# Transposing h, x and y by 64-row halves on two row tiles of TensorE

**Profile.** How to read it: one execution, slowest core, us unless ns; L and a number is a source line. 1 busy time by engine, 2 the same in 40 slices (tenths; PEclk the granted TensorE clock), 3 DMA queues, 4 the chain that set the end, 5 groups by cost and what they waited for, 6 DMA issues and landing times.

```text
span 735.2 us, 14351 instructions
## 1 busy us (share of the span) xinstructions
PE 709.6 (97%) x4552; PEld 617.1 (84%) x4553; DVE 301.9 (41%) x814; ACT 194.0 (26%) x529; POOL 208.9 (28%) x230
## 2 busy tenths in 40 slices
PE   7999999999999999999999699999999999999995
PEld 5777777887788888888888599899998998998994
DVE  4888887845644444444454411212111112112110
ACT  5889897222220000000021212012111111120210
POOL 6565442474260000000063242122222222222221
PEclk9999999999999999999999899999999999999999
DMA  6684341496552100010134310200200101000001
GB/s 174 196 292 155 125 159 35 188 336 183 171 187 71 29 14 29 14 29 14 29 130 144 75 57 1 86 1 1 86 1 14 72 0 69 17 0 29 16 0 44
DMA packets 29032, 60.15 MB, mean 82 GB/s; under 512 B 7873, under 2 KB 8385, under 8 KB 28993
## 3 DMA queue, kind: packets, MB, share of 16 engines
q1 hardware_dynamic: 20448, 34.82, 15.0%
q10 hardware_dynamic: 5632, 15.34, 6.1%
q0 software_dynamic: 2912, 9.48, 3.4%
HBM read 44.12 MB, written 11.57 MB: 76 GB/s over the span
## 4 chain that ended last, share of the span: by engine, by line
PE 89%; ACT 5%; DVE 2%; issue 2%; DMA 1%; DVEq 0%; SPq 0%; POOL 0%; ACTq 0%; POOLq 0%
PE bank4and L1145 5%; PE bank4and L1147 5%; PE bank4and L1146 5%; PE bank0and L1420 5%; PE bank6and L1147 5%; PE bank6and L1145 5%; PE bank0and L1422 5%; PE bank6and L1146 5%; PE bank0and L1421 5%; PE bank2and L1420 5%; PE bank2and L1422 5%; PE bank2and L1421 5%; PE bank0and L1145 4%; PE bank0and L1147 4%; PE bank0and L1146 4%; PE bank6and L1194 4%
## 5 line engine op out<-in xcount | busy, mean ns | idle before, releaser
L547 POOL TENSOR_TENSOR wall<-stage,wall 128x2048 fp32r<-128x2048 f32 (+1 forms) x10 | 45.9, 4595 | 206.3 <-ACT wall L736 153.9
L1119 DVE TENSOR_TENSOR ab_sb<-a_sb,bank2and 128x384 f32<-128x384 f32 x48 | 26.6, 555 | 178.4 <-PE bank2and L1422 178.4
L570 POOL TENSOR_TENSOR abT_lo<-ab_sb,abT_hi 128x384 fp32r<-128x384 f32 x48 | 48.6, 1013 | 147.3 <-ACT abT_hi L761 147.3
L626 ACT ACTIVATE prob<-neg_s,neg_max 128x256 f32<-128x256 f32 (+2 forms) x160 | 74.2, 470 | 3.3 <-DVE neg_max L846 3.3
L757 ACT ACTIVATE a_sb<-bank0and 128x384 f32<-128x384 f32 x48 | 23.6, 492 | 178.5 <-PE bank0and L1422 178.5
L1420 PE MATMUL bank0and<-yT_hi,wall 128*128 128x384 f32 x192 | 65.1, 339 | 4.3 <-issue 4.3
L1422 PE MATMUL bank0and<-yT_hi,wall 128*128 128x384 f32 x192 | 64.9, 338 | 0.0
L1421 PE MATMUL bank0and<-yT_lo,wall 128*128 128x384 f32 x192 | 64.9, 338 | 0.0
L1420 PE MATMUL bank2and<-yT_hi,wall 128*128 128x384 f32 x192 | 64.6, 336 | 0.0
L1422 PE MATMUL bank2and<-yT_hi,wall 128*128 128x384 f32 x192 | 64.5, 336 | 0.0
L1421 PE MATMUL bank2and<-yT_lo,wall 128*128 128x384 f32 x192 | 64.5, 336 | 0.0
(11 more groups left out here) (227 smaller groups left out, 1443.8 us busy)
## 6 DMA issues: line engine op xcount, KB each, us to landing
stage<-in_moe_w ACTq DMA_DIRECT2D x12, 1024.0 KB, 5.6
x_cur<-x_sorted SPq DMA_DIRECT2D x28, 256.0 KB, 2.8
v_sb<-in_v SPq DMA_DIRECT2D x16, 320.0 KB, 4.4
qT<-in_q SPq DMA_DIRECT2D x14, 320.0 KB, 3.0
kT<-in_k SPq DMA_DIRECT2D x14, 320.0 KB, 3.6
row_landed<-in_moe_w SPq DMA_DIRECT2D x8, 512.0 KB, 4.9
y_cur<-y_sb SPq DMA_DIRECT2D x5, 768.0 KB, 3.6
wout_sb<-in_moe_w_out SPq DMA_DIRECT2D x4, 512.0 KB, 6.2
```

The source lines that it names most:

```text
L547: return pool.tensor_tensor(wall[:, ds(lo_at, CH)], stage[j % 2], wall[:, ds(hi_at, CH)].bitcast(F32), ALU.subtract)
L570: pool.tensor_tensor(abT_lo[:, f, :], ab_sb[f % 2], abT_hi[:, f, :].bitcast(F32), ALU.subtract).then_inc(ab_lo_done, 1)
L626: act.activation(prob[u][0:rows, 0:nk], neg_s[u % 5][0:rows, 0:nk], ACT.Exp, scale=-1.0, bias=neg_max[0:rows, u:u + 1], accum_out=rowsum[j ...
L1119: dve.tensor_tensor(ab_sb[f % 2], a_sb[f % 2], bank[2 + f % 2][:, 0:BN], ALU.mult).then_inc(ab_ready, 1)
```

**Starting point.**

- time, median of 3 runs: 735.03 us (734.94 to 736.64)
- the profiled execution's own time: 736.98 us
- its span on the core: 735.2 us
- TensorE matmul busy: 709.6 us, 97% of the span
- VectorE busy: 301.9 us, 41%
- ScalarE busy: 194.0 us, 26%
- chain that ended last: TensorE's share: 89%
- transposes of h (L1324): 152, eight in each of 19 steps
- transposes of x (L1298): 84, four in each of 21 groups
- transposes of y (L1290): 72, four in each of 18 groups

**Reference program.**

```python
attn_out = _attn_ref(q, k, v)                  # 4 x 8 heads x 576 x 64, causal window of 128
x = attn_out.transpose(0, 2, 1, 3).reshape(2304, 512)
# experts: each token goes to the one of 8 with the largest logit
for e in range(8):
    mask = e_idx == e
    h = np.maximum(x[mask] @ w1[e], 0.0)       # 512 -> 1024
    out[mask] = gate_w[mask, None] * (h @ w2[e])   # 1024 -> 512
# last network
a = out @ m_w1                                 # 512 -> 1024
b = out @ m_w2
return ((a * b) @ m_w3) @ m_wout               # 1024 -> 1024 -> 512
```

**Change tried.** A helper `four_blocks` transposes four 128x128 blocks as eight pieces of 64 rows: rows 0 to 63 go to the first bank of a pair of PSUM banks and rows 64 to 127 to the second, 64 columns for each block. The two pieces of a block use the upper and the lower 64 rows of the array. All groups of h, of y and of x (but for the first two of x) take this form. x no longer lands in bank 4: from its third group on it lands in banks 2 and 3, which it shares with the first half of h, and the second half of h lands in banks 6 and 7. y lands in banks 4 and 5 (the first three tiles in three different pairs). Waits are added where banks are now shared, and the readers take their input through a view over two banks.

```diff
@@ -302,7 +303,15 @@
         def late_bank(g):
 
-            return bank[7] if g == FC - 1 else bank[2 + g % 2]
+            return bank[5] if g == FC - 1 else bank[2 + g % 2]
+
+        def by_half(pair):
+
+            return two_banks(pair)[:, :, 0:4 * HALF].rearrange("p g (c t) -> p c g t", t=HALF)
+
+        def halves(t):
+
+            return t.rearrange("p c (g t) -> p c g t", g=2)
@@ -744,11 +753,10 @@
-            def high_yT(b, banks):
+            def high_yT(b, pairs):
                 for t in range(BT):
                     act.wait_ge(yT_psum, b * BT + t + 1)
-                    act.activation(yT_hi[:, :, t * P:(t + 1) * P], banks[t].rearrange("p (c q) -> p c q", c=KC),
-                                   ACT.Copy).then_inc(yT_hi_done, 1)
+                    act.activation(halves(yT_hi[:, :, t * P:(t + 1) * P]), by_half(pairs[t]), ACT.Copy).then_inc(yT_hi_done, 1)
...
@@ -1027,10 +1035,13 @@
             def split_x(s):
                 dve.wait_ge(sx_psum, s + 1)
-                flat = bank[4].rearrange("p (c q) -> p c q", c=KC)
-                dve.tensor_copy(sx_hi, flat).then_inc(sx_hi_done, 1)
+                if isinstance(s, int) and s < 2:
+                    landed, hi, lo = bank[4].rearrange("p (c q) -> p c q", c=KC), sx_hi, sx_lo
+                else:
+                    landed, hi, lo = by_half(1), halves(sx_hi), halves(sx_lo)
+                dve.tensor_copy(hi, landed).then_inc(sx_hi_done, 1)
                 dve.wait_ge(sx_hi_done, s + 1)
-                dve.tensor_tensor(sx_lo, flat, sx_hi.bitcast(F32), ALU.subtract).then_inc(sx_ready, 1)
+                dve.tensor_tensor(lo, landed, hi.bitcast(F32), ALU.subtract).then_inc(sx_ready, 1)
@@ -1042,10 +1053,10 @@
                 for n in range(2):
                     dve.wait_ge(hT_psum, s * 2 + n + 1)
                     past_wait(dve)
-                    dve.tensor_copy(hT_hi[:, n * 4:n * 4 + 4, :], bank[2 + n].rearrange("p (c q) -> p c q", c=4)).then_inc(hT_hi_done, 1)
+                    hi, lo = [halves(t[:, n * 4:n * 4 + 4, :]) for t in (hT_hi, hT_lo)]
+                    dve.tensor_copy(hi, by_half(1 + 2 * n)).then_inc(hT_hi_done, 1)
                     dve.wait_ge(hT_hi_done, s * 2 + n + 1)
-                    dve.tensor_tensor(hT_lo[:, n * 4:n * 4 + 4, :], bank[2 + n].rearrange("p (c q) -> p c q", c=4),
-                                      hT_hi[:, n * 4:n * 4 + 4, :].bitcast(F32), ALU.subtract).then_inc(hT_ready, 1)
+                    dve.tensor_tensor(lo, by_half(1 + 2 * n), hi.bitcast(F32), ALU.subtract).then_inc(hT_ready, 1)
...
@@ -1284,18 +1295,28 @@
-            def transpose_y_tile(t, src, dst):
-
-                for n in range(KC):
-                    ins = pe.transpose(dst[:, n * P:(n + 1) * P], src[:, t * DM + n * P:t * DM + (n + 1) * P], ident)
-                ins.then_inc(yT_psum, 1)
+            def four_blocks(pair, src):
+
+                for n in range(4):
+                    ins = half_transposes([bank[2 * pair + g][:, n * HALF:(n + 1) * HALF] for g in range(2)],
+                                          src[:, n * P:(n + 1) * P], 2)
+                return ins
+
+            def transpose_y_tile(t, src, pair):
+
+                four_blocks(pair, src[:, t * DM:(t + 1) * DM]).then_inc(yT_psum, 1)
 
             def transpose_sx(s, j, half):
                 pe.wait_ge(x_ld[j], (half + 1) * 16)
                 need(pe, sx_ready, s)
-                for n in range(KC):
-                    ins = pe.transpose(bank[4][:, n * P:(n + 1) * P], x_cur[j][:, n * P:(n + 1) * P], ident)
+                if isinstance(s, int) and s < 2:
+                    for n in range(KC):
+                        ins = pe.transpose(bank[4][:, n * P:(n + 1) * P], x_cur[j][:, n * P:(n + 1) * P], ident)
+                else:
+                    pe.wait_ge(hT_ready, s * 2 - 3)
+                    past_wait(pe)
+                    ins = four_blocks(1, x_cur[j])
                 ins.then_inc(sx_psum, 1)
@@ -1318,17 +1339,18 @@
             def transpose_h(s):
                 pe.wait_ge(h_ready, s + 1)
+                pe.wait_ge(sx_ready, s + 2)
+                past_wait(pe)
                 for half in range(2):
-                    for n in range(4):
-                        at = (half * 4 + n) * P
-                        ins = pe.transpose(bank[2 + half][:, n * P:(n + 1) * P], h_sb[:, at:at + P], ident)
-                    ins.then_inc(hT_psum, 1)
+                    four_blocks(1 + 2 * half, h_sb[:, half * 512:(half + 1) * 512]).then_inc(hT_psum, 1)
 
             def second_product(s):
...
                 need(pe, y_added, s)
+                if isinstance(s, int) and s == 0:
+                    pe.wait_ge(late_ready, FC)
@@ -1431,10 +1454,10 @@
                 for t in range(BT):
                     if not is_last:
-                        if t >= 2:
-                            pe.wait_ge(yT_ready, (b + 1) * BT + t - 1)
+                        if t >= 1:
+                            pe.wait_ge(yT_ready, (b + 1) * BT + t)
                             past_wait(pe)
-                        transpose_y_tile(t, y_cur, bank[4 + t % 2])
+                        transpose_y_tile(t, y_cur, 2)
```

More of the change, by code:

```diff
@@ L57, in attention_moe_kernel @@
     CB = QT * B
+    FIRST_Y = (3, 0, 1)
     scale = 1.0 / float(D) ** 0.5
@@ L771, in final_block @@
                 if not is_last:
-                    high_yT(b + 1, (bank[4], bank[5], bank[4]))
-            high_yT(0, (bank[6], bank[7], bank[4]))
+                    high_yT(b + 1, (2, 2, 2))
+            high_yT(0, FIRST_Y)
             high_w34()
@@ L1105, in _, with low_yT @@
                     maybe_two_steps(it)
-            def low_yT(b, t, src):
+            def low_yT(b, t, pair):
                 dve.wait_ge(yT_hi_done, b * BT + t + 1)
-                dve.tensor_tensor(yT_lo[:, :, t * P:(t + 1) * P], src.rearrange("p (c q) -> p c q", c=KC),
-                                  yT_hi[:, :, t * P:(t + 1) * P].bitcast(F32), ALU.subtract).then_inc(yT_ready, 1)
+                hi, lo = [halves(y[:, :, t * P:(t + 1) * P]) for y in (yT_hi, yT_lo)]
+                dve.tensor_tensor(lo, by_half(pair), hi.bitcast(F32), ALU.subtract).then_inc(yT_ready, 1)
             def final_block(b, is_first, is_last):
@@ L1121, in final_block @@
                     if not is_last:
-                        low_yT(b + 1, t, bank[4 + t % 2])
+                        low_yT(b + 1, t, 2)
                     dve.wait_ge(o_psum, b * BT + t + 1)
@@ L1128, in _ @@
             for t in range(BT):
-                low_yT(0, t, (bank[6], bank[7], bank[4])[t])
+                low_yT(0, t, FIRST_Y[t])
             final_block(0, True, False)
@@ L1147, in three, with half_transposes @@
                 return pe.matmul(dst, lo, whi, start=False, stop=end)
-            def half_transposes(dst, src, halves):
-                for g in range(halves):
+            def half_transposes(dst, src, count):
+                for g in range(count):
                     rows = slice(g * HALF, (g + 1) * HALF)
@@ L1393, in _, with first_y_tiles @@
                 maybe_two_steps(it)
[L1395 to L1398, removed]
+            def first_y_tiles(rounds):
+                pe.wait_ge(y_added, E + 1)
+                transpose_y_tile(0, y_sb, FIRST_Y[0])
+                pe.wait_ge(sx_ready, rounds + 2)
+                pe.wait_ge(y_added, E + 2)
+                for t in range(1, BT):
+                    transpose_y_tile(t, y_sb, FIRST_Y[t])
             with pe.If(steps < LIKELY + 1):
-                pe.wait_ge(sx_ready, LIKELY + 2)
-                pe.wait_ge(y_added, E + 2)
-                transpose_y_tile(2, y_sb, bank[4])
+                first_y_tiles(LIKELY)
                 no_steps(ROUNDS - LIKELY)
@@ L1406, in _ @@
                     maybe_two_steps(it)
-                pe.wait_ge(sx_ready, ROUNDS + 2)
-                transpose_y_tile(2, y_sb, bank[4])
+                first_y_tiles(ROUNDS)
             def gated(b, is_first):
```

**Effect.** New time over old: 1.0371, so slower.

The changed kernel takes 763.37 us (760.16 to 765.71) against 734.99 us (734.49 to 736.64): a ratio of 1.0371, 95% interval 1.0341 to 1.0401, so slower by 28 us. The profiled execution took 765.71 us, its span 763.9 us.

What follows compares the result with a forecast made beforehand. TensorE was taken to bound the kernel where the change acts, so only its transpose time counted: h 4.2 us less, x and y 1.1 less, together about 5.3, giving 729.8 us, between 726.0 and 733.5.

Steps and rivals of the forecast that it cites:

- the sum: TensorE's transposes in the expert steps: 4.2 us saved on h plus 1.1 on x and y, together about 5.3 us.
- h at 0.22 us less a step: Transposes of h: 16 halves cost 0.50 to 0.64 us in place of 0.80, in 19 steps 4.2 us less.
- x and y at 0.03 less a group: Transposes of x and y: eight halves cost 0.25 to 0.39 us in place of 0.35, in 37 groups 1.1 us less.
- The 0.39 us that I read for eight halves ahead of a 128-row product: Time of eight halves before a 128-row product, read in the attention stage (101.35 to 101.74); taken as nearer to this case.
- the midpoint of 0.25 and 0.39: Price of eight halves of x or y, between 0.25 us before more 64-row work and 0.39 before a 128-row product.
- The new waits, priced at nothing: Waits on the split of x or h that held the shared banks: several microseconds after that split, so no cost.
- TensorE does set the end: Where the change acts, the chain of waits puts 89% of the span on TensorE; VectorE's splits run beneath the products.
- VectorE's reads over two banks: VectorE's reads alternate between two banks but move as many elements; no cost was added for them.
- The way to a slower time that was named: Halves paid at whole length, 0.46 us for eight: x and y lose 0.11, h 0.12, giving 741 us; slower had chance 0.06.

**Why the prediction was wrong.**

The prediction was 729.8 us, a gain of 5.3; the measured time is 763.37 us, a loss of 28.

**Main cause: TensorE's instruction stream, which the sum left out.** The prediction took the product to begin as soon as the transposes are through the array. It begins once its instructions are there, and ahead of them the stream has to read two table values into registers and pass its waits, about 1.8 us from the start of the first read. Before the change that ran unseen: the stream stood some 32 instructions ahead of the array, which were 16 of h (eight weight loads, eight matmuls) and as many of the second product, almost 3 us of work, and the read began at 339.9 us, with the transposes at 342.03. Cutting each transpose in two made h 32 instructions by itself, 0.7 us of work. The stream now got to its reads only when the transposes began (346.3 against 346.21 us), and TensorE stood still for 1.09 us before the first product in 17 steps. Moving the two reads ahead of the transposes, with all else as changed, brought 763.4 down to 743.6 us: some 20 of the 28 us. The same move in the kernel before gained nothing (ratio 0.9986, 0.9960 to 1.0013). With h whole again, x and y by halves and the reads left behind the transposes, the read began 2.2 us ahead of them and the gap was gone, although the wait and the semaphore increment that the change puts ahead of h were still there: it is the number of instructions that uses up the lead, not the added wait. The Trainium skill, in "Advanced Engine Details and Errata", section Engine Queue Depths, gives TensorE's queue as 64 and calls it complicated with tiling; the traces here agree only in that there is a limit, for in the steps counted (one in each of four kernels) the stream stood 32 to 36 instructions ahead when a read began, weight loads and matmuls counted.

**The halves themselves: h at 0.22 us less a step was mis-sized, x and y at 0.03 less a group had the wrong sign.** The 0.39 us that I read for eight halves ahead of a 128-row product was right (0.39 to 0.40 measured). But the midpoint of 0.25 and 0.39 was taken for the price, and the starts on either side of the group were left out: into an x group it takes 0.32 us instead of 0.23, and the second product matmul comes 0.33 us behind the first instead of 0.32. The product matmuls on either side of a group of x (its first transpose at 336.12) and of one of h (342.03) in the kernel before:

```profile
335.88 0.40 PE L1147 MATMUL bank0and<-wall,sx_lo 128*128 x1
...
336.79 0.39 PE L1146 MATMUL bank4and<-wall,hT_hi 128*128 x1
...
341.80 0.40 PE L1147 MATMUL bank4and<-wall,hT_lo 128*128 x1
...
343.14 0.40 PE L1146 MATMUL bank0and<-wall,sx_hi 128*128 x1
```

In all an x group, or a y group between output products, takes 1.05 us against 0.90 before where 0.45 would pass without one; with the reads early a group of h takes 1.29 against 1.34. Eight halves more add 0.24 us, four whole blocks 0.45. So 0.36 us (1.05 less 0.45 and 0.24) are paid for each visit to half-array tiles, where whole transposes pay nothing (0.90 less 0.45 and 0.45). Four blocks by halves save 0.21 of this and so lose 0.15; the eight of h save 0.42 and gain 0.05 a step. With h alone by halves and the reads early the kernel took 0.9987 of the time before (0.9959 to 1.0016), nothing that can be measured. "TensorEngine Tiling (Array Packing)" in the Trainium skill says under Key Properties that changing the tiling mode drains TensorE; the wider starts around each group agree, though no run here tells a drain from another cost of the change.

**The new waits, priced at nothing, cost some 4.6 us at the ends of the expert stage.** In the steady steps the splits are done microseconds earlier, as the prediction had it (x's at 342.87 us for the transposes of h at 346.21). In the first and the last step they are not: the first transposes of h waited 1.6 us for the split of x in the bank they share, and the last x 2.24 us for that of h. The register reads held behind this second wait took 1.73 us more, which is no loss, since TensorE stood still for 1.72 us there before the change as well. Behind both places the granted clock fell to 0.50 for some 3.3 us, and eight products lost about 0.2 us each. With x whole in a bank of its own and the reads early the kernel was level with the one before (1.0011, 0.9990 to 1.0033) and the clock stayed at 1.00. How much of this last step down, from 743.6 to 737.5 us, is the waits and how much x by halves was not run apart. By the rows of the two it is 2.6 us for the x groups (0.15 in each of 17 steps) and 4.6 us for the ends: 3.6 at the last step (13.67 against 10.04 us from its transposes of h to the first of y) and 1.0 at the first (11.22 against 10.16 us from the second x group to the second product). That is 1 us more than the medians differ.

**What held.** TensorE does set the end, VectorE's reads over two banks cost no more than before (691 ns for each low part of x and h, 691 and 692 before), and the pieces do pass the array faster than whole transposes. The way to a slower time that was named, 741 us with each group's halves paid at whole length, held in part: x and y did lose, 0.15 us a group where it had 0.11, but through the starts on both sides and not at whole length, and h did not lose its 0.12 a step.

**What to carry to other kernels.**

An engine with hardly an idle gap may be kept so by how far its instruction stream runs ahead; a change that makes short instructions out of long ones uses up that lead, so look for register reads, branches and waits behind the place and move them ahead of the short work. Idle time put down to "issue" was the sign here, and the line of the register reads, asked for by itself, gave its start. Sum a switch of tile form over the starts on both sides of the group, not over the group alone; and when buffers come to be shared, price the wait in the first and last rounds, where the work that hid it is missing.

**What the runs showed of the hardware.**

- Reading two table values into TensorE's registers and passing the waits behind them took about 1.8 us (346.2 to 348.0), and when such a read began, TensorE's stream stood 32 to 36 instructions ahead of the array, in one step counted in each of four kernels.
- A visit to half-array tiles between products cost about 0.36 us beyond its pieces, of which eight cost 0.24 us; the same four blocks whole cost 0.45 us and nothing beyond.
- In the last step two idle stretches of 2.24 and 1.73 us, with 0.5 us of transposes between them, were followed by the clock's lower level for some 3.3 us; one idle stretch of 1.72 us at the same place in the kernel before was not. With the reads early a single stretch of 1.61 us in the first step was, so the number of stretches does not decide.
